# Last stage of an attention and expert kernel: weight addresses in batches, and a first layer that streams 256 columns and is summed outside TensorE

**Trace summary.** The page is one execution under the profiler, slowest core; times in us unless marked ns, Lnnn a source line. Parts: engine busy times, 40 slices in busy tenths (PEclk is TensorE's granted clock), DMA queues, the critical chain, the costliest instruction groups (busy, mean ns, idle before and its releaser), DMA issues.

```text
span 2218.5 us, 34602 instructions
## 1 busy us (share of the span) xinstructions
PE 2119.1 (96%) x13112; PEld 1272.6 (57%) x13113; DVE 982.2 (44%) x1565; ACT 684.1 (31%) x1351; POOL 131.8 (6%) x163
## 2 busy tenths in 40 slices
PE   5999899999999999999999999999999993999998
PEld 4888765555555555555555555555555563666665
DVE  5787845544454443444443444444444224222221
ACT  3555522333232332233332333332232220121211
POOL 0122220000000000000000000000000001111110
PEclk9999989999999999999999999999999985999999
DMA  6322011122122113212212211231222217211500
GB/s 183 89 61 64 22 39 38 39 77 85 68 77 76 39 39 114 77 39 77 78 44 109 76 39 39 77 114 39 76 77 76 105 48 303 105 40 71 214 10 7
DMA packets 93080, 169.03 MB, mean 76 GB/s; under 512 B 60438, under 2 KB 60566, under 8 KB 89760
## 3 DMA queue, kind: packets, MB, share of 16 engines
q1 hardware_dynamic: 88960, 157.92, 20.3%
q0 software_dynamic: 4000, 9.45, 1.2%
HBM read 126.19 MB, written 44.83 MB: 77 GB/s over the span
## 4 chain that ended last, share of the span: by engine, by line
PE 91%; DVE 5%; issue 2%; ACT 1%; POOL 0%; DMA 0%; DVEq 0%; POOLq 0%
PE ps L618 34%; PE ps L601 34%; PE ps L728 8%; PE ps L743 6%; PE ps L546 3%; PE ps L525 2%; PE ps L559 2%; DVE arena L955 1%; DVE fm L948 1%; PE ps L638 1%; PE ps L710 1%; PE ps L514 0%; DVE vm L1043 0%; PE ps L534 0%; DMA arena<-x_rows,rti 0%
## 5 line engine op out<-in xcount | busy, mean ns | idle before, releaser
L601 PE MATMUL ps<-arena 128*128 128x384 f16 x4608 | 774.7, 327 | 0.4 <-issue 0.4
L618 PE MATMUL ps<-arena 128*128 128x512 f16 x3456 | 773.4, 380 | 0.0
L601 PEld LDWEIGHTS ps<-arena 128*128 128x128 f16 x4608 | 451.5, 98 | 315.1 <-issue 3.4
L618 PEld LDWEIGHTS ps<-arena 128*128 128x128 f16 x3456 | 339.4, 98 | 395.0 <-issue 5.4
L842 ACT ACTIVATE arena<-ps 128x384 f32<-128x384 f32 x384 | 188.5, 491 | 1030.6 <-PE ps L601 1018.6
L1084 DVE TENSOR_TENSOR arena<-arena 128x384 f16<-128x384 f32 x384 | 214.3, 558 | 328.2 <-ACT arena L846 327.3
L1139 DVE SCALAR_TENSOR_TENSOR arena<-ps,wt,arena 128x512 f32<-128x512 f32 x126 | 94.6, 751 | 459.0 <-PE ps L618 459.0
L728 PE MATMUL ps<-arena 128*128 128x128 f16 x2400 | 180.9, 223 | 8.6 <-DVE arena L1329 8.3
L846 ACT ACTIVATE arena<-ps 128x384 f16<-128x384 f32 x384 | 186.0, 484 | 0.0
L728 PEld LDWEIGHTS ps<-arena 128*128 x2400 | 156.7, 98 | 37.6 <-issue 10.0
L1013 DVE SCALAR_TENSOR_TENSOR arena<-arena,wsc 128x1024 f16<-128x1024 f32 x128 | 164.2, 1285 | 6.2 <-ACT arena L811 6.1
(11 more groups left out here) (185 smaller groups left out, 1020.6 us busy)
## 6 DMA issues: line engine op xcount, KB each, us to landing
arena<-in_moe_w_dram SPq DMA_DIRECT2D x32, 2048.0 KB, 9.0
split_weights<-arena SPq DMA_DIRECT2D x16, 2048.0 KB, 7.4
arena<-split_weights SPq DMA_DIRECT2D x8, 4096.0 KB, 12.9
arena<-in_q_dram SPq DMA_DIRECT2D x16, 288.0 KB, 3.4
arena<-in_k_dram SPq DMA_DIRECT2D x16, 288.0 KB, 3.9
arena<-in_v_dram SPq DMA_DIRECT2D x1, 4608.0 KB, 16.0
x_rows<-arena SPq DMA_DIRECT2D x18, 256.0 KB, 3.8
arena<-in_v_dram SPq DMA_DIRECT2D x32, 128.0 KB, 2.3
```

The costliest lines, as they stand in the source:

```text
L601: last = pe.matmul(o, ring[:, slot, sw, FF * c + 128 * j:FF * c + 128 * j + 128], xT[:, sx, c, BLK * blk:BLK * blk + BLK], start=(n == 0), ...
L618: last = pe.matmul(ps[:, Y_PS + tt, :], hbuf[:, blk % 2, sh, f, 128 * tt:128 * tt + 128], ring[:, slot, 2 + sw, D * f:D * f + D], start=(n ...
```

**Timings so far.**

- median time: 2216.9 us
- profiled execution: 2220.18 us
- its span: 2218.5 us
- PE busy: 2119.1 us (96%)
- DVE, ACT, POOL busy: 44%, 31%, 6%
- last stage, first layer (L728): 2400 matmuls, 180.9 us
- last stage, second layer (L743): 600 matmuls, 133.6 us

**Reference program.**

```
attn_out = attention(q, k, v, w_phi)              # exponential features, 32 heads, then 2304 rows of 512
x = dense_moe(x)                                  # all 8 experts on all rows, weights P by Sinkhorn steps
# third stage:
xn = x / (norm(x) + 1e-6);  en = emb / (norm(emb) + 1e-6)
logits = xn @ en.T / tau
expert_idx = argmax(logits, axis=1);  gate_w = softmax(logits)[expert_idx]
for e in range(8):
    h = maximum(x[mask_e] @ w1[e], 0.0)           # 512 -> 1024
    out[mask_e] = gate_w[mask_e] * (h @ w2[e])    # 1024 -> 512
```

**Change tried.** In `hidden2` the addresses of sixteen weight blocks (two chunks) are lowered to registers ahead of their matmuls, in `output2` all sixteen of the second layer. The high weight half is multiplied with the high and low half of the rows in one matmul of 256 columns, whose two results stand in different columns of PSUM; the low weight half adds to the first of them. So a tile's first layer takes all four banks and has 64 matmuls. ScalarE copies the second result (scaled) to the new buffer `t2x`, VectorE adds the first and writes the sum to `t2`; ScalarE then takes Relu of it into fp16, and VectorE forms max(t2, 0) minus that half. TensorE waits for both readers before it overwrites a half, and its loop over tile pairs is unrolled.

```diff
+        ring_bytes = arena[:, O_RING // 4:(O_RING + RING * 8 * WCOLS) // 4].bitcast(dt.uint8)\
+            .rearrange("p (r n) -> p r n", r=RING)
...
+        t2x = take(2 * 512).rearrange("p (u b n) -> p u b n", u=2, b=2)
...
+        H2_PS = ps[:, 1:5, :].rearrange("p (h b) (s k n) -> p h b s k n", h=2, s=2, k=2)
...
+            slots = {}
+
+            def weight_at(slot, m, col, n):
+                first = 2 * (WCOLS * m + col)
+                return ring_bytes[:, slot, first:first + 2 * n].bitcast(f16)
+
             def hidden2(s, u):
...
                 for hf in range(2):
-                    if due(2 * (s - 2) + hf + 1):
-                        pe.wait_ge(h2hi_done, 2 * (s - 2) + hf + 1)
+                    if due(2 * (s - 1) + hf + 1):
+                        pe.wait_ge(m1_read, 2 * (s - 1) + hf + 1)
+                        pe.wait_ge(m1_sum, 2 * (s - 1) + hf + 1)
                     for jj in range(4):
                         j = 4 * hf + jj
-                        n = 0
+                        if jj % 2 == 0:
+                            w = {(j + a, c, sw): weight_at(slot, sw, FF * c + 128 * (j + a), 128)
+                                 for a in range(2) for c in range(KC) for sw in range(2)}
+                            for a in w.values():
+                                pe.lower_ap(a, for_matmul_weights=True)
+                        o = H2_PS[:, hf, jj // 2, :, jj % 2, :]
                         for c in range(KC):
-                            for sw, sx in ((0, 0), (0, 1), (1, 0)):
-                                last = pe.matmul(ps[:, 1 + 2 * u + hf, 128 * jj:128 * jj + 128],
-                                                 ring[:, slot, sw, FF * c + 128 * j:FF * c + 128 * j + 128],
-                                                 x2T[:, u, sx, c, :], start=(n == 0), stop=(n == 3 * KC - 1))
-                                n += 1
+                            pe.matmul(o, w[j, c, 0], x2T[:, u, :, c, :], start=(c == 0), stop=(c == KC - 1),
+                                      skip_group_check=True)
+                            last = pe.matmul(o[:, 0, :], w[j, c, 1], x2T[:, u, 0, c, :], start=False,
+                                             stop=(c == KC - 1), skip_group_check=True)
                     last.then_inc(m1_done, 1)

             def output2(s, u):
-                slot = pe.value_load(rti[0:1, 2, s:s + 1] if isinstance(s, int) else rti[0:1, 2, bass.ds(s, 1)],
-                                     min_val=0, max_val=RING - 1)
+                w = {(f, sw): weight_at(slots[s], 2 + sw, D * f, D) for f in range(FC) for sw in range(2)}
+                for a in w.values():
+                    pe.lower_ap(a)
...
-            tiles2(pe, step2)
+            for s in range(MT):
+                step2(s, s % 2)
...
ScalarE, h_rows:
-                        act.wait_ge(h2lo_done, 2 * s + hf - 1)
-                    act.activation(t2[:, hf, :], ps[:, 1 + 2 * u + hf, :], ACT.Relu, scale=2.0 ** -HDOWN)
+                        act.wait_ge(m1_sum, 2 * s + hf - 1)
+                    act.activation(t2x[:, hf, :, :], H2_PS[:, hf, :, 1, :, :].rearrange("p b k n -> p b (k n)"),
+                                   ACT.Copy, scale=2.0 ** -HDOWN).then_inc(m1_read, 1)
+                for hf in range(2):
+                    act.wait_ge(m1_sum, 2 * s + hf + 1)
...
                     act.activation(h2[:, u, 0, 4 * hf:4 * hf + 4, :].rearrange("p c n -> p (c n)"),
-                                   ps[:, 1 + 2 * u + hf, :], ACT.Relu, scale=2.0 ** -HDOWN)\
-                       .then_inc(h2hi_done, 1)
+                                   t2[:, hf, :], ACT.Relu).then_inc(h2hi_done, 1)
...
VectorE, h_lo:
                 for hf in range(2):
+                    dve.wait_ge(m1_read, 2 * s + hf + 1)
+                    if due(2 * s + hf - 1):
+                        dve.wait_ge(h2lo_done, 2 * s + hf - 1)
+                    dve.scalar_tensor_tensor(out=t2[:, hf, :].rearrange("p (b n) -> p b n", b=2),
+                                             in0=H2_PS[:, hf, :, 0, :, :].rearrange("p b k n -> p b (k n)"),
+                                             scalar=2.0 ** -HDOWN, in1=t2x[:, hf, :, :],
+                                             op0=ALU.mult, op1=ALU.add).then_inc(m1_sum, 1)
+                for hf in range(2):
                     dve.wait_ge(h2hi_done, 2 * s + hf + 1)
-                    dve.tensor_tensor(...)
+                    dve.scalar_tensor_tensor(out=h2[:, u, 1, 4 * hf:4 * hf + 4, :].rearrange("p c n -> p (c n)"),
+                                             in0=t2[:, hf, :], scalar=0.0,
+                                             in1=h2[:, u, 0, 4 * hf:4 * hf + 4, :].rearrange("p c n -> p (c n)"),
+                                             op0=ALU.max, op1=ALU.subtract).then_inc(h2lo_done, 1)
```

More of the change, by code:

```diff
@@ L249, in moe_attention_kernel @@
         m1_done, h2hi_done, h2lo_done = sem("m1_done"), sem("h2hi_done"), sem("h2lo_done")
+        m1_read, m1_sum = sem("m1_read"), sem("m1_sum")
         y2_done, yo_done = sem("y2_done"), sem("yo_done")
@@ L711, in turn2 @@
                 last.then_inc(xtr_done, 1)
+            slots = {}
+            def weight_at(slot, m, col, n):
+                first = 2 * (WCOLS * m + col)
+                return ring_bytes[:, slot, first:first + 2 * n].bitcast(f16)
             def hidden2(s, u):
-                slot = pe.value_load(rti[0:1, 2, s:s + 1] if isinstance(s, int) else rti[0:1, 2, bass.ds(s, 1)],
-                                     min_val=0, max_val=RING - 1)
-                need = pe.value_load(rti[0:1, 1, s:s + 1] if isinstance(s, int) else rti[0:1, 1, bass.ds(s, 1)],
-                                     min_val=16, max_val=16 * E)
+                slots[s] = slot = pe.value_load(rti[0:1, 2, s:s + 1], min_val=0, max_val=RING - 1)
+                need = pe.value_load(rti[0:1, 1, s:s + 1], min_val=16, max_val=16 * E)
                 pe.wait_ge(w2_in, need)
@@ L720, in hidden2 @@
                 for hf in range(2):
-                    if due(2 * (s - 2) + hf + 1):
-                        pe.wait_ge(h2hi_done, 2 * (s - 2) + hf + 1)
+                    if due(2 * (s - 1) + hf + 1):
+                        pe.wait_ge(m1_read, 2 * (s - 1) + hf + 1)
+                        pe.wait_ge(m1_sum, 2 * (s - 1) + hf + 1)
                     for jj in range(4):
                         j = 4 * hf + jj
-                        n = 0
-                        for c in range(KC):
-                            for sw, sx in ((0, 0), (0, 1), (1, 0)):
-                                last = pe.matmul(ps[:, 1 + 2 * u + hf, 128 * jj:128 * jj + 128],
-                                                 ring[:, slot, sw, FF * c + 128 * j:FF * c + 128 * j + 128],
-                                                 x2T[:, u, sx, c, :], start=(n == 0), stop=(n == 3 * KC - 1))
-                                n += 1
+                        if jj % 2 == 0:
[4 more added lines that the diff above has]
+                        o = H2_PS[:, hf, jj // 2, :, jj % 2, :]
+                        for c in range(KC):
+                            pe.matmul(o, w[j, c, 0], x2T[:, u, :, c, :], start=(c == 0), stop=(c == KC - 1),
+                                      skip_group_check=True)
+                            last = pe.matmul(o[:, 0, :], w[j, c, 1], x2T[:, u, 0, c, :], start=False,
+                                             stop=(c == KC - 1), skip_group_check=True)
                     last.then_inc(m1_done, 1)
             def output2(s, u):
-                slot = pe.value_load(rti[0:1, 2, s:s + 1] if isinstance(s, int) else rti[0:1, 2, bass.ds(s, 1)],
-                                     min_val=0, max_val=RING - 1)
+                w = {(f, sw): weight_at(slots[s], 2 + sw, D * f, D) for f in range(FC) for sw in range(2)}
+                for a in w.values():
+                    pe.lower_ap(a)
                 pe.wait_ge(h2lo_done, 2 * s + 2)
@@ L742, in output2 @@
                     for sh, sw in ((0, 0), (0, 1), (1, 0)):
-                        last = pe.matmul(ps[:, 5 + u, :], h2[:, u, sh, f, :], ring[:, slot, 2 + sw, D * f:D * f + D],
+                        last = pe.matmul(ps[:, 5 + u, :], h2[:, u, sh, f, :], w[f, sw],
                                          start=(n == 0), stop=(n == 3 * FC - 1))
@@ L748, in step2 @@
             def step2(s, u):
-                if not isinstance(s, int) or s + 1 < MT:
+                if s + 1 < MT:
                     hidden2(s + 1, 1 - u)
-                if not isinstance(s, int) or s + 2 < MT:
+                if s + 2 < MT:
                     turn2(s + 2, u)
@@ L1333, in h_lo @@
                 for hf in range(2):
+                    dve.wait_ge(m1_read, 2 * s + hf + 1)
[6 more added lines that the diff above has]
+                for hf in range(2):
                     dve.wait_ge(h2hi_done, 2 * s + hf + 1)
```

(7 more changed lines are left out.)

**After the run.** Faster: a run takes 2.6% less time than it did.

The changed kernel takes 2155.2 us, median of 4 runs (2150.28 to 2163.61), against 2216.8 us before (2209.71 to 2217.93, 4 runs): ratio 0.974, 95% interval 0.9715 to 0.9766. That is 61.6 us less, where 24 us were forecast. The profiled execution took 2157.47 us, its span is 2155.7 us.

The account below looks back on a forecast made before the run. TensorE's matmuls were taken to bound the last stage: 1.0 us less a tile, 25 us over 25 tiles, less some 1.5 us visible at the start, net 24 us. Predicted 2193 us, range 2183 to 2213 us.

Parts of the forecast that it names:

- 24 us were forecast: Whole kernel: net gain of the change, after 25 us gained over 25 tiles and some 1.5 us visible at the start.
- What bounds the stage: Last stage: TensorE bounds it; between its tiles only 0.47 us is issue, the rest matmuls.
- 0.47 us of issue: Last stage, before the second layer: TensorE's issue time in the chain, expected to stay after the change.
- The 128-column ones stay at about 72 ns.: First layer: the 32 remaining narrow matmuls keep their cost of about 72 ns each.
- The wide matmul at 115 ns: First layer: a 256-column matmul costs 112 ns, perhaps 115 with a fixed part; 32 of them a tile.
- the estimate from the dense layer: Wide matmul's cost, from the dense layer's 384-column matmuls: 168 ns, or 0.438 ns a column, so 112 ns for 256.
- all of its 25 us: First layer: 64 matmuls and weight loads instead of 96 save 1.0 us a tile, 25 us over 25 tiles.
- The addresses: TensorE's queue: sixteen at once cost what they do singly, less a third; most of that hidden behind queued matmuls.
- The strongest way to the other side: Last stage: each batch stops TensorE 0.3 to 0.5 us, five times a tile; 2235 us. Slower was given 0.09.
- the 1.0 us forecast: First layer: gain a tile, from 6.98 us to 32 x (115 + 72) = 5.98 us.
- The start of the stage: Start of the last stage, where no second layer runs: some 1.5 us of the added pieces become visible.
- ScalarE and VectorE stay off the path: Last stage: added copies and sums are hidden; chain about 4 us against 0.6 + 5.4 us of other TensorE work.

Follow-up runs that it names:

- the starved kernel: The kernel before, unrolled, against the same with the first layer's slot register kept for the second: 2212.5 us with the load, 2198.9 us without it.
- the one with room: Kernel with batches and 96 matmuls (2159.5 us), against the same with the slot loaded again ahead of the second layer: 2164.7 us.

**Why the prediction was wrong: TensorE waited for its own queue, not for its array.**

The main cause of the gain is the number of address instructions on TensorE's queue. Before, each tile had 80 of them, one for every one or two matmuls that read another weight block, and the queue started one of them every 124 ns, 46 ns of which is the instruction itself; the first layer's matmuls, three for two such instructions, could have started every 56 ns. After, there are 15. With the addresses alone changed, and the 96 narrow matmuls left as they were, the kernel took 2159.5 us; the whole change takes 2155.2 us and the kernel before 2216.8 us. With the addresses fixed in the program it took 2158.5 us.

Point by point:

**What bounds the stage.** The prediction said that matmuls bound it, since the chain held only 0.47 us of issue a tile. That step failed, and all else follows from it. The chain charges a matmul with the time to the start of the next one, so the time of the address instructions was booked as matmul: the profile showed PE busy in 1.00 of 1.00 us where only 12 matmuls started and 18 fit. The row on which the estimate of the wide matmul rested could have told: at 384 columns in 168 ns, a 128-column matmul should take 56 ns, and 73 were measured. The prediction took those 17 ns for a cost of the narrow matmul.

**"The 128-column ones stay at about 72 ns."** They fell to 55.8 ns (5.36 us for 96, a weight load before each, with the addresses alone changed). This one term was mis-sized by 16 ns x 32 = 0.5 us a tile, the wide one by 6 ns x 32 = 0.2 us. The Trainium skill, on the page "TensorE: Matmul & The Clock Gate", section "Wait — 56ns, not 53.3ns?", gives 55.6 ns for back-to-back matmuls of 128 columns at the high clock, and the trace agrees. The Trainium skill, on the same page, section "Back-to-back issue gap", gives some 81 ns for a stream of weight loads and matmuls of 128 columns and 131 ns for 512. Here they were 55.8 and 216 ns (5.18 us for 24), so the measurement decides against these two figures for this kernel.

**The wide matmul at 115 ns.** It takes 109 ns (a pair's 165 less 56); the estimate from the dense layer was good. But the 256-column form and the outside sum bring little: with them and the addresses as before the kernel took 2212.4 us, no better than the unrolled loop alone (2212.5 us), and over the batches they bring 0.08 us a tile (10.98 to 10.90), 2 us in all. The prediction had ascribed all of its 25 us to them.

**The addresses.** The prediction had them cost the queue a third less and be hidden, and kept the 0.47 us of issue. In fact the 80 instructions became 15, with 80 additions in place of 240 operations. From one packed instruction to the next are 132 to 138 ns, so by this estimate they take 2.1 us of the queue a tile where the 80 took 9.9: four fifths less, not a third. The issue of 0.42 us, 0.18 us of the transposes and 0.17 us of the second layer went as well, 0.77 us a tile that the prediction had left in. With the 0.7 us of the first layer that is the difference between the 1.0 us forecast and the 2.47 us measured. The strongest way to the other side, that each batch stops TensorE for 0.3 to 0.5 us, did not come about at all: no issue is left in the steady tiles. (Its own figures, a loss of 1 us on each of 25 tiles, would have given 2242 us and not 2235.)

**Where the 2.48 us a tile come from**, by kernels that differ in one thing each: unrolling the loop 0.28 us (13.38 to 13.10); keeping the slot register 0.43 us (to 12.67); one operation an address instead of three 0.62 us (to 12.05); half as many address instructions 1.04 us (to 11.01), and the full batches 0.03 us more (to 10.98); the 256 columns 0.08 us (to 10.90). The order matters: once the queue keeps up, each of the others is worth almost nothing. Loading the slot again costs 0.16 us then, not 0.43.

**The start of the stage.** Some 1.5 us of the longer chain were expected to show there, and that came out: ahead of the second tile's first layer TensorE stood 2.2 us before and 3.5 us after, since the rows are split only after the first tile's sums and differences. What was not foreseen is that the layer behind the longer wait started at a granted clock of 0.50 for 3.2 us, where the kernel before had 1.00. With the split between the halves of the first tile it stood 0.3 us. That ScalarE and VectorE stay off the path in all other tiles was right: TensorE was busy for 240.00 of 240.00 us there.

What stays open is why 124 ns pass from one address instruction to the next when one takes 46. In the kernel before it was 124 ns, and with a third of the first layer's matmuls and weight loads left out too, so it isn't the number of matmuls between them; whether the queue waits for the result before it passes the weight load on was not tested. In the starved stretches that load started 49 ns after the instruction's end.

**What to carry to other kernels.**

Before costing a change, compare the measured spacing of a matmul with that of a longer one of the same profile, scaled by columns. Where the short one is off (here 73 ns against 56), the columns alone don't set it, and what does has to be found by an experiment: here removing matmuls gained nothing, and removing the instructions between them gained nearly all. A count of matmuls in a stretch holds those that merely run on into it, so take spacings from starts. With weight addresses taken from a register, count the instructions that compute them on TensorE's queue: form them from one base with one addition each, and lower at least two together, so that they are packed into one instruction. Register loads that can be kept should be.

**What the hardware showed that was not expected.**

An instruction that computes one address from a register holds up TensorE's queue for longer than two matmuls of 128 columns take (124 ns to the next with three operations, 113 with one, 115 with the two additions of two addresses, against 2 x 55.8 ns), and adding 32 matmuls with their weight loads between the same 64 address instructions lengthened a tile by only 0.23 us. A further register operation inside such an instruction cost 4 to 6 ns. A register load with its check cost 0.43 us a tile in the starved kernel and 0.16 us in the one with room. A busy TensorE is no proof that the array sets the pace: the kernel before was shown busy for 280.46 of 290.00 us in this stage, and the same matmuls fit into 18% less time a tile (10.98 against 13.38 us).
